# Attention front end on one core: another order of the loads, products over all 128 rows, more identity products

## What was changed

- `band` holds the mask on all 128 partitions (four copies of the 32 rows), and the mask product is `identb` by `band` over 128 rows; `sel` goes.
- The pooled q of the two heads lies in `qdz`, with zeros in the other head's rows, so the pooled scores are products over 128 rows.
- `fill` has three products ahead of each pooled unit; in the first four units (pooled and local) it has six.
- On SP the pooled v of a pair is loaded ahead of q and k of the pair two further on, and the slab of a step is the one of three pairs back, where it was two; its wait is for the split of a slab one earlier.

```diff
-            def load_v(hp, n):
-                par, b = n % 2, n % B
+            def load_pooled_v(hp, n):
+                b = n % B
                 wait(sp, vsum, hp * B + n)
...
+            def load_local_v(hp, n):
+                par, b = n % 2, n % B
                 wait(sp, pv, hp * (B * 2) + (2 * n - 2))
...
             def load_item(hp, n):
                 static = isinstance(hp, int)
+                j = hp * B + (n - V_LAG)
+                if not static or 0 <= j < NPAIR:
+                    load_pooled_v(hp, n - V_LAG)
                 if not static or hp * B + n < NPAIR:
                     load_qk(hp, n)
                 if static and hp == 0 and n == 0:
                     load_small()
-                if static and hp * B + n < V_LAG:
-                    return
-                j, par = hp * B + (n - V_LAG), (n - V_LAG) % 2
-                split = hp * B + (n - V_LAG - 1)
-                load_v(hp, n - V_LAG)
-                if not static or j < NWA:
-                    wait(sp, w_lo, split)
+                if not static or 0 <= j < NPAIR:
+                    load_local_v(hp, n - V_LAG)
+                j, par = hp * B + (n - W_LAG), (n - W_LAG) % 2
+                if not static or 0 <= j < NWA:
+                    wait(sp, w_lo, hp * B + (n - W_LAG - 1))
                     load_slab(j, wraw[:, par], wraw_in[par])
...
-                pool.tensor_tensor(qdT[:, :], qsum[:, :, 0], qsum[:, :, 1], ALU.add).then_inc(q_pooled, 1)
+                for h in range(2):
+                    own = slice(h * D, (h + 1) * D)
+                    pool.tensor_tensor(qdz[own, h, :], qsum[own, :, 0], qsum[own, :, 1], ALU.add).then_inc(q_pooled, 1)
+                    pool.wait_ge(q_pooled, 2 * a.p + (h + 1))
...
-                            last = pe.matmul(ps[0:QD, o:o + SD], qdT[h * D:(h + 1) * D, t * QD:(t + 1) * QD],
-                                             kdT[h * D:(h + 1) * D, :], start=True, stop=True)
+                            last = pe.matmul(ps[0:QD, o:o + SD], qdz[:, h, t * QD:(t + 1) * QD], kdT[:, :],
+                                             start=True, stop=True)
...
-                    pe.matmul(bank(LB, 2 * NG * KL).rearrange("p (n w) -> p n w", n=2 * NG),
-                              sel[:, :, :].rearrange("p a b -> p (a b)"),
-                              band[:, :].unsqueeze(1).to_broadcast([QL, 2 * NG, KL]), start=True, stop=False)
+                    pe.matmul(bank(LB, 2 * NG * KL).rearrange("p (n w) -> p n w", n=2 * NG), identb[:, :],
+                              band[:, :].unsqueeze(1).to_broadcast([P, 2 * NG, KL]), start=True, stop=False)
...
-        FILL = 2
+        FILL, FILL_FIRST = 3, 6
...
-                if a.on and a.kind == 0:
+                n = FILL_FIRST if isinstance(m, int) and m == 0 else FILL if a.kind == 0 else 0
+                if a.on and n:
                     wait(pe, shifted, a.u - 1)
-                    fill(DB, FILL)
+                    fill(DB if a.kind == 0 else LB, n)
```

More of the change, by code:

```diff
@@ L120, in build @@
         qsum = alloc(att, "qsum", [P, SD, 2])
-        qdT = alloc(att, "qdT", [P, SD])
+        qdz = alloc(att, "qdz", [P, 2, SD])
         kdT = alloc(att, "kdT", [P, SD])
         prob_l = alloc(att, "prob_l", [P, 2 * NG, KL])
-        sel = alloc(att, "sel", [QL, NC, QL], BF16)
         alloc(att, "to_xh", [P, 32])
@@ L134, in build @@
         srec_d = alloc(att, "srec_d", [QD, 4])
-        band = alloc(att, "band", [QL, KL], BF16)
+        band = alloc(att, "band", [P, KL], BF16)
         edge = alloc(att, "edge", [QL, 2, KL], BF16)
@@ L413, in _ @@
         def _(sp):
-            V_LAG = 2
+            V_LAG, W_LAG = 2, 3
             def load_small():
@@ L543, in _ @@
             link(pool.memset(band[:, :], 0.0))
[L544 to L548, removed]
+            for c in range(NC):
+                rows = band[c * QL:(c + 1) * QL, :]
+                link(pool.affine_select(out=rows, in_=rows, compare_op=ALU.is_ge, fill=-1e30,
+                                        base=0, pattern=[[1, KL]], channel_multiplier=-1))
+                link(pool.affine_select(out=rows, in_=rows, compare_op=ALU.is_ge, fill=-1e30,
+                                        base=2 * REACH, pattern=[[-1, KL]], channel_multiplier=1))
             link(pool.memset(edge[:, :, :], 0.0))
@@ L587, in pool_q @@
                 pool.wait_ge(turned_out, a.p * ROUNDS + 2)
-                wait(pool, q_pooled, a.p)
+                wait(pool, q_pooled, 2 * a.p)
                 wait(pool, scored, 2 * a.p - 1)
@@ L907, in _ @@
                 dve.memset(kz[h * D:(h + 1) * D, :, 1 - h, :], 0.0)
+                dve.memset(qdz[h * D:(h + 1) * D, 1 - h, :], 0.0)
             dve.sem_inc(kz_clear, 1)
@@ L1305, in scores @@
                     pe.wait_ge(k_pooled, 2 * a.p + 2)
-                    pe.wait_ge(q_pooled, a.p + 1)
+                    pe.wait_ge(q_pooled, 2 * a.p + 2)
                     for t in range(2):
@@ L1402, in _ @@
                 fill(DB, 3)
-            pe.wait_ge(const_done, 11)
+            pe.wait_ge(const_done, 16)
             def ffn_in(i, j):
```

## The computation

```python
q_d, k_d, v_d = (x.reshape(B, H, S // 4, 4, D).mean(axis=3) for x in (q, k, v))
out_up = np.repeat(sm_attn(q_d, k_d, v_d), 4, axis=2)      # "pooled" attention
mask = np.abs(pos[:, None] - pos[None, :]) < 4
scores = np.where(mask, scale * q @ k.T, -1e9)             # "local" attention
return out_up + softmax(scores) @ v
...
h = x @ w_in
g = h * np.tanh(softplus(h))
x = g @ w_out
...
# experts: argmax of x @ w_gate + bias, then relu(x @ w1[e]) @ w2[e]
```

## Where the time went without the edit

| | us |
|---|---|
| median of 3 runs | 937.84 |
| the runs | 924.27 to 943.41 |
| profiled execution | 931.71 |
| its span | 929.9 |
| attention, start to the last turn back on PE | about 224 |
| PE busy over the span | 885.3 (95%) |
| chain that ended last, share of PE | 87% |
| DMA share over the span, the queue of SP | 19.6% |

### Its profile

The page is one execution under the profiler, slowest core; times in us unless marked ns, Lnnn a source line. Parts: engine busy times, 40 slices in busy tenths (PEclk is TensorE's granted clock), DMA queues, the critical chain, the costliest instruction groups (busy, mean ns, idle before and its releaser), DMA issues.

```text
span 929.9 us, 17036 instructions
## 1 busy us (share of the span) xinstructions
PE 885.3 (95%) x5614; PEld 742.9 (80%) x5615; DVE 421.7 (45%) x879; ACT 379.9 (41%) x746; POOL 171.1 (18%) x197
## 2 busy tenths in 40 slices
PE   7999889998999999999999999999699999999995
PEld 4776667776988998998998998998578888888883
DVE  3435343464665555555555555668762111111110
ACT  3335443453555445445445444466043222222221
POOL 5334344351221001001001002000311111111110
PEclk8558775598999999999999999999799999999998
DMA  8565765850100000000000000211061111111100
GB/s 153 106 137 94 151 133 101 157 97 24 46 23 34 2 1 7 27 0 0 34 0 0 34 0 0 83 67 68 35 226 36 45 45 41 37 45 45 45 34 13
DMA packets 89638, 51.70 MB, mean 56 GB/s; under 512 B 65920, under 2 KB 78720, under 8 KB 89600
## 3 DMA queue, kind: packets, MB, share of 16 engines
q1 hardware_dynamic: 86480, 41.26, 19.6%
q0 software_dynamic: 3120, 9.96, 3.2%
HBM read 41.77 MB, written 9.70 MB: 55 GB/s over the span
## 4 chain that ended last, share of the span: by engine, by line
PE 87%; DVE 3%; POOL 2%; issue 2%; DMA 2%; ACT 2%; SPq 1%; POOLq 0%; DVEq 0%; ACTq 0%
PE ps L1555 8%; PE ps L1557 8%; PE ps L1556 8%; PE ps L1445 7%; PE ps L1446 7%; PE ps L1447 7%; PE ps L1419 7%; PE ps L1424 7%; PE ps L1418 7%; PE ps L1297 2%; PE ps L1361 2%; PE ps L1354 2%; PE ps L1578 2%; PE ps L1324 2%; PE ps L1374 2%
## 5 line engine op out<-in xcount | busy, mean ns | idle before, releaser
L800 ACT ACTIVATE Eb<-ps 128x384 f32<-128x384 f32 x96 | 47.2, 492 | 146.2 <-PE ps L1424 146.2
L1418 PE MATMUL ps<-xh,WA 128*128 128x384 f32 x288 | 98.0, 340 | 0.9 <-ACT xh L773 0.9
L1419 PE MATMUL ps<-xh,WA 128*128 128x384 f32 x288 | 98.5, 342 | 0.0
L1068 DVE TENSOR_SCALAR Tb<-Eb 128x384 f32<-128x384 f32 x96 | 35.4, 368 | 132.6 <-ACT Eb L800 132.5
L1445 PE MATMUL ps<-WA,gh 128*128 128x512 f32 x216 | 86.7, 402 | 0.0
L1447 PE MATMUL ps<-WA,gl 128*128 128x512 f32 x216 | 85.4, 395 | 0.0
L1446 PE MATMUL ps<-WA,gh 128*128 128x512 f32 x216 | 85.2, 394 | 0.0
L620 POOL TENSOR_TENSOR xl<-xT,xh 128x384 fp32r<-128x384 f32 x24 | 26.8, 1147 | 287.0 <-ACT xh L773 287.0
L809 ACT ACTIVATE Rb<-Tb 128x384 f32<-128x384 f32 x96 | 50.5, 526 | 64.6 <-DVE Tb L1070 64.6
L1078 DVE TENSOR_TENSOR Eb<-Eb,Rb 128x384 f32<-128x384 f32 x96 | 53.8, 560 | 32.8 <-ACT Rb L811 32.8
L1250 DVE TENSOR_TENSOR hTl<-ps,hTh 128x1024 fp32r<-128x1024 f32 x19 | 23.3, 1225 | 97.2 <-ACT hTh L863 97.2
(11 more groups left out here) (244 smaller groups left out, 1807.5 us busy)
## 6 DMA issues: line engine op xcount, KB each, us to landing
wsraw<-in_moe_w_dram SPq DMA_DIRECT2D x32, 256.0 KB, 3.4
qraw<-in_q_dram SPq DMA_DIRECT2D x32, 144.0 KB, 3.4
kraw<-in_k_dram SPq DMA_DIRECT2D x32, 144.0 KB, 3.6
vdraw<-in_v_dram SPq DMA_DIRECT2D x32, 144.0 KB
y_rows<-yrow SPq DMA_DIRECT2D x6, 768.0 KB, 3.6
vz<-in_v_dram SPq DMA_DIRECT2D x32, 128.0 KB
wraw<-in_moe_w_in_dram SPq DMA_DIRECT2D x12, 256.0 KB, 2.7
wraw<-in_moe_w_out_dram SPq DMA_DIRECT2D x12, 256.0 KB, 3.1
```

The lines of the kernel that those rows point to most:

```text
L1418: pe.matmul(dst, hi, xh[:, kk, :], start=(kk == 0), stop=False)
L1419: pe.matmul(dst, lo, xh[:, kk, :], start=False, stop=False)
```

## On the chip

The edit saved 5.1% of the run time.

| | before | changed |
|---|---|---|
| median, us | 939.71 (4 runs) | 883.84 (4 runs) |
| the runs, us | 924.27 to 943.41 | 882.80 to 884.24 |
| ratio | | 0.9491, 95% interval 0.9373 to 0.961 |
| span of the profiled execution, us | 929.9 | 882.5 |

The kernel is 5% faster. The forecast was 908 us, 890 to 932 us; 883.84 us is 24 us under that, and 6 us under the lower end of the range. The kernel before was measured once more here, and its median went from 937.84 to 939.71 us; the ratio applied to the 937.84 us gives 890.1 us, which lies in the range, by 0.1 us.

A forecast was written before the change was run, and what follows sets the result against it. Half clock on TensorE and SP's slab wait were to pace the first 224 us: 40 us plus 9 us gained, less 6 us for products, is 43 us; 13 us given back leaves 30 us, so 908 us, range 890 to 932 us.

The forecast's parts named there:

- The order takes the split's wait off the loop: SP's load queue around 90 to 120 us: slab every 13.59 us no longer held; three pairs times 3 us, 9 us gained.
- More work of PE leaves the half clock sooner: TensorE in the first 224 us: extra identity products and fuller rows end half clock sooner; nine pairs times 4.4 us, 40 us.
- a third of the slow pairs stay: Attention pairs at half clock: a third were taken to remain slow, giving back 13 us of the 43 us gain.
- 20 more products at the start cost 6 us: First units of the attention: 20 added identity products, up to 0.3 us each, were to cost 6 us.
- the pairs before: Attention before the change: nine pairs at half clock, 14.95 us each, and three of the slow load loop, 13.59 us apart.
- 10.5 us a pair: Attention after the change: estimated pace at full clock, from roughly 9 us of transfers a pair, 14 later identity products included.
- If as many pairs stay slow, about 935 us: Attention: if as many pairs as before stay at half clock, loop gain and product cost cancel, near 935 us; no separate chance.

## Looking back

### Why the prediction was right in direction and too small

- **Main cause.** The attention's pace: twelve pairs of heads took 163.4 us before and 115.8 us in the changed kernel, and the last attention product came 47.8 us earlier in traces whose spans differ by 47.4 us. Before, pairs took 14.95 us where the granted clock was at half, and the queue of the loads let a slab go only every 13.59 us, since it waited for the split of the one before; changed, a pair takes 9.63 to 9.73 us at a clock of 1.00. The larger part is the new order of the loads: alone it gave 880 us in three of six runs and 898 to 903 us in the other three. The added identity products and the fuller rows (mask product and pooled scores over 128 rows) are what makes the runs alike, 882.80 to 884.24 us; without the new order they gave only 919.42 us.
- **"The order takes the split's wait off the loop": right.** With the old order and everything else changed the kernel took 919.42 us, 36 us more than the changed kernel's 883.84, at 13.3 us from slab to slab; a part of the 36 us may be the clock, 0.91 instead of 1.00 from 20 to 160 us. Of the two parts of the order, the slab one pair later does it (with the pooled v back in its place: 884.40 us); with the slab in its old place and the pooled v first it was 895.41 us, with slabs 10.6 us apart.
- **"More work of PE leaves the half clock sooner": right, but the work that the change adds is worth less than the order.** In the new order, without any identity products and without the fuller rows, the clock stayed at 0.50 from 20 to 160 us and the kernel took 949.86 us. The fuller rows alone made it 892.14 us, three and six identity products alone 878.75 us: 58 to 71 us between a kernel at half clock and one at full, at the same order. But the kernel before has two identity products already. What the change adds to them took the median with the new order from 889.38 to 883.84 us, and with the old order from 937.44 us, the kernel before in that measurement, to 919.42 us.
- **The step that was mis-sized most: "a third of the slow pairs stay", 13 us given back.** None stayed; the granted clock of the attention was 1.00. With the new order and nothing else changed, that fear was right for half of the runs (898 to 903 us against 880 us, with a half clock from 20 to 90 us in the one that was traced).
- **"20 more products at the start cost 6 us": wrong, they cost nothing that can be seen.** The first local product with v starts at 29.32 us, and at 29.90 us before. With two identity products and none more at first, full rows kept, the time was 884.30 us. The first 20 us ran at 0.89 of the full clock there, and later the third product lies in a wait of TensorE for ACT; the pair takes 9.63 us either way.
- **Two errors that cancel, by luck: the pairs before, and "10.5 us a pair".** The sum took nine pairs at 14.95 us and three at 13.59 us, 175 us together, where the twelve took 163.4 us: while SP issued a slab every 13.59 us, single pairs took from 9.6 to 17.4 us, and the clock there was not full as the prediction says but 0.77 from 90 to 120 us, with 0.50 from 100 to 110 us. After the change it took 126 us for the twelve, where they took 115.8 us. The gain of the pairs thus came out nearly right, 49 us against 47.6. The 10.5 us rest on 9 us of transfers a pair; the DMA share was 0.69 from 20 to 160 us, 6.6 us of a pair, at 170 GB/s, and TensorE had no wait for DMA. So 30 us, with the 13 and the 6 us put back and 2 us taken off, is the 47 to 48 us of the two traces.
- **What the prediction didn't price: the full rows cost 5 us.** With the mask product over 32 rows and the pooled scores over 64 rows put back and all else changed, the kernel took 878.75 us. About half of it is a later start, 2.4 us behind POOL's longer list of constants; the rest is pace, 9.67 us a pair against 9.48 us, since the eight products of the pooled scores take 1.15 us for 0.71.
- **"If as many pairs stay slow, about 935 us": no run tests it.** The nearest one had the new order, identity products only in the first steps and no fuller rows; its clock fell shortly after 60 us, and the median was 934.82 us. Its pairs then took 14.1 us, having no identity products to carry, so that the figure agrees is in part chance.

Open: in the changed kernel either of the two ways of holding the clock can be taken out at little cost (892.14 us without identity products, 878.75 us without the fuller rows), so what each does there can't be stated as a share. Where the clock falls in the longer executions of kernels with few identity products and without fuller rows (895.65 and 916.54 us among others at 878 and 879, their mean granted clock 0.956 and 0.928 against 0.985 and 0.983), and why not in each, was not seen in a trace.

The best version measured is the new order with three and six identity products and without the fuller rows, 878.75 us (877.74 to 880.53), 5 us under the changed kernel.

### What to carry to other kernels

Read a stretch in which TensorE is 100% busy together with its granted clock: at 0.50 the same work takes up to twice as long, and filling work in the waits can make the kernel faster; here, in the new order and without the fuller rows, taking out all identity products cost 71 us. When one queue issues the loads of several buffers in program order, look for the wait that closes a loop through it, and put the transfer whose buffer comes free last behind one more round. Add filling work only as long as the loop is set by other engines, and prefer the form that costs nothing: the third identity product was free, the fuller rows took 5 us. Look at the spread of the runs and not at the best one: the order alone was 3 us faster than the changed kernel in half of its runs, and 14 to 19 us slower in the others.

### What the runs showed of the hardware

The granted clock in this kernel does not follow the busy share of the profile. Without identity products, TensorE was busy 140.00 of 140 us at a clock of 0.50, and 123.49 of 140 us at 0.94 with the same products but for two kinds of them over more rows. The Trainium skill, "TensorE: Matmul & The Clock Gate", section "Part 1: The HAM clock gate (the "warmup" mystery)", says that "the default state is throttled, and activity releases the throttle". A trace whose clock rises once the work is fuller agrees in direction; but a TensorE that the profile shows busy without a gap, for 140 us, was not released, and here the measurement decides.

Without the fuller rows, the half clock lasted once it was there: at 0.50 from 20 to 70 us and again from 130 to 180 us before, at 0.51 from 20 to 90 us with the order alone, at 0.50 from 20 to 225 us without identity products, at 0.53 from 60 to 160 us and 0.50 to 210 us with them in the first steps only. TensorE shows almost no gap in these stretches. In the first two of these kernels it did end well before the attention was over, and no run shows what ended it. With the fuller rows no trace has more than about 20 us of it: the longest is 0.50 and 0.78 in the two stretches of 10 us from 160 us on, in the old order with the rest changed.

The kernels whose clock can fall this way spread widely from run to run: 924.27 to 943.41 us before, 880.15 to 902.61 us with the order alone, against 882.80 to 884.24 us with the whole change.

The DMA share does not measure the bytes alone: from 20 to 160 us it was 0.69 at 170 GB/s in the changed kernel and 0.92 at 168 GB/s without the fuller rows. Why is not shown.
